# Last row stores moved to the weight queue, and three weight splits moved one step on, in an attention and routed-experts kernel

### What does this kernel compute?

```python
attn_out = _attn_ref(r, k, v, w, u)      # linear attention with decay: 4 x 8 heads, 768 steps, 48 wide
x = attn_out.transpose(0, 2, 1, 3).reshape(3072, 384)
h = np.maximum(x @ w_in, 0.0)            # dense layer, 384 -> 2048 -> 384
x2 = h * h @ w_out
logits = x2 @ w_gate                     # 8 experts, each takes 3072 / 8 = 384 tokens
for idx in np.argsort(-logits.flatten()):    # greedy by logit, under each expert's capacity
    tok, e = idx // 8, idx % 8
    if assigned[tok] < 0 and counts[e] < 384:
        assigned[tok] = e
        counts[e] += 1
for e in range(8):
    mask = assigned == e
    out[mask] = np.maximum(x2[mask] @ w1[e], 0.0) @ w2[e]
```

### What was edited?

The stores of the last block's four row tiles are issued by SyncE, ahead of the loads of the expert weights on its queue, each after ScalarE's copy of it; ScalarE only copies. In the first dense block the splits of chunks 5, 6 and 7 are made at the end of steps 7, 9 and 11 (before: 6, 8 and 10), on both ScalarE and VectorE.

```diff
         def chunk_at(s, att, moe, post):
 
             if moe and not post:
-                return {1: 2, 3: 3, 5: 4, 6: 5, 8: 6, 10: 7}.get(s)
+                return {1: 2, 3: 3, 5: 4, 7: 5, 9: 6, 11: 7}.get(s)
             return None
...
             sp.wait_ge(st_x2, 16 * (EARLY + 1))
             sp.wait_ge(st_half_hi, 16 * (SPLIT * NF1 + 1))
             sp.wait_ge(st_half_lo, 16 * (SPLIT * NF1 + 1))
+            for b in range(BATCH):
+                sp.wait_ge(row_done, EARLY + b + 1)
+                sp.dma_start(x2_dram[b * SEQ + (NC - 1) * CHUNK:b * SEQ + NC * CHUNK, :],
+                             x2last[b]).then_inc(st_last[b % 2], 16)
             for k in range(NE):
                 sp.wait_ge(widx_done, k + 1)
                 row = nc.sync.value_load(widx[0:1, k:k + 1], min_val=0, max_val=(NE - 1) * 128)
...
             for b in range(BATCH):
                 act.wait_ge(x2_mm, EARLY + b + 1)
                 copy(x2last[b], x2_bank(b)).then_inc(row_done, 1)
-                act.wait_ge(row_done, EARLY + b + 1)
-                act.dma_start(x2_dram[b * SEQ + (NC - 1) * CHUNK:b * SEQ + NC * CHUNK, :],
-                              x2last[b]).then_inc(st_last[b % 2], 16)
```

### What did one profiled run look like?

How to read it: one execution, slowest core, us unless ns; L and a number is a source line. 1 busy time by engine, 2 the same in 40 slices (tenths; PEclk the granted TensorE clock), 3 DMA queues, 4 the chain that set the end, 5 groups by cost and what they waited for, 6 DMA issues and landing times.

```text
span 808.2 us, 16862 instructions
## 1 busy us (share of the span) xinstructions
PE 790.9 (98%) x6669; PEld 656.8 (81%) x6669; DVE 539.8 (67%) x1278; ACT 275.0 (34%) x519; POOL 179.5 (22%) x169
## 2 busy tenths in 40 slices
PE   9999999999999999999999999988999999999996
PEld 5677777777777777777777888667999999999996
DVE  7888667776677777777776545574867758677321
ACT  3543324333433343334343444311222122221321
POOL 5632232212222222222220040001122221231211
PEclk9999999999999999999999999998999999999999
DMA  8744225666666666666784566327457566664950
GB/s 277 233 134 134 83 94 184 223 209 208 201 210 213 216 198 217 216 217 207 221 260 171 184 207 199 131 93 254 149 227 272 173 229 202 232 247 146 341 217 30
DMA packets 62911, 158.73 MB, mean 196 GB/s; under 512 B 8304, under 2 KB 11632, under 8 KB 62832
## 3 DMA queue, kind: packets, MB, share of 16 engines
q1 hardware_dynamic: 56304, 143.49, 53.1%
q0 software_dynamic: 3072, 9.44, 3.6%
q10 hardware_dynamic: 3456, 4.72, 1.6%
HBM read 106.24 MB, written 51.38 MB: 195 GB/s over the span
## 4 chain that ended last, share of the span: by engine, by line
PE 89%; DVE 5%; DMA 2%; issue 2%; ACT 2%; SPq 0%; POOL 0%; POOLq 0%; ACTq 0%; DVEq 0%
PE ACC L1507 23%; PE U L1494 23%; PE U L1684 13%; PE ACC L1697 12%; PE P L1595 3%; PE P L1375 3%; PE P L1392 2%; PE P L1464 2%; PE ACC L1544 1%; PE P L1384 1%; DMA urow<-in_u 1%; PE P L1476 1%; DVE WL L936 1%; ACT tok L823 1%; DVE HL L1019 1%
## 5 line engine op out<-in xcount | busy, mean ns | idle before, releaser
L1007 DVE TENSOR_TENSOR hr<-hr 128x512 f32<-128x512 f32 x96 | 68.8, 717 | 81.1 <-ACT hr L769 81.1
L1494 PE MATMUL U<-XH,WH 128*128 128x512 f32 x288 | 114.4, 397 | 0.2 <-issue 0.2
L1494 PE MATMUL U<-XH,WL 128*128 128x512 f32 x288 | 113.9, 395 | 0.0
L1494 PE MATMUL U<-XL,WH 128*128 128x512 f32 x288 | 113.7, 395 | 0.0
L769 ACT ACTIVATE hr<-U 128x512 f32<-128x512 f32 x96 | 57.2, 596 | 158.4 <-PE U L1494 158.4
L1507 PE MATMUL ACC<-HH,WH 128*128 128x512 f32 x252 | 105.8, 420 | 0.0
L1507 PE MATMUL ACC<-HL,WH 128*128 128x512 f32 x252 | 100.2, 398 | 0.0
L1507 PE MATMUL ACC<-HH,WL 128*128 128x512 f32 x252 | 100.2, 397 | 0.0
L1035 DVE TENSOR_TENSOR stage<-stage 128x512 fp32r<-128x512 f32 x80 | 70.4, 880 | 22.7 <-ACT stage L749 21.0
L749 ACT ACTIVATE HH<-hr 128x512 fp32r<-128x512 f32 x84 | 53.1, 632 | 85.1 <-DVE hr L1007 85.1
L883 ACT ACTIVATE HH<-U 128x384 fp32r<-128x384 f32 x64 | 31.4, 491 | 146.0 <-PE U L1684 143.0
(11 more groups left out here) (245 smaller groups left out, 1467.2 us busy)
## 6 DMA issues: line engine op xcount, KB each, us to landing
stage<-in_ew SPq DMA_DIRECT2D x80, 256.0 KB, 3.7
split_high<-stage SPq DMA_DIRECT2D x80, 256.0 KB, 2.0
split_low<-stage SPq DMA_DIRECT2D x80, 256.0 KB, 2.5
WH<-split_high SPq DMA_DIRECT2D x40, 512.0 KB, 6.1
WL<-split_low SPq DMA_DIRECT2D x40, 512.0 KB, 6.8
tok<-in_tok SPq DMA_DIRECT2D x24, 640.0 KB, 6.9
rk<-in_rk SPq DMA_DIRECT2D x22, 448.0 KB, 5.8
stage<-in_dw SPq DMA_DIRECT2D x8, 768.0 KB, 6.1
```

The lines of the kernel that those rows point to most:

```text
L1007: tt(hr[:, s % 2, :], hr[:, s % 2, :], hr[:, s % 2, :], ALU.mult).then_inc(sq_done, 1)
L1494: ins = mm(U[s % 2][:, :], w_up((WH, WL)[a], k, s), (XH, XL)[b][:, q, k, :], start=(n == 0), stop=(n == 3 * KT - 1))
```

### How long did it take before?

| what | value |
|---|---|
| time, median of 3 executions | 807.4 us (807.03 to 810.37) |
| profiled execution | 810.05 us, its span 808.2 us |
| TensorE matmul busy | 790.9 us, 98% of the span |
| VectorE busy | 539.8 us, 67% |
| ScalarE and GpSimd busy | 275.0 us (34%) and 179.5 us (22%) |
| TensorE's share of the chain that ended last | 89% |
| first dense block | from about 30 us |
| token indices of the first gather written by VectorE | 541.50 us |
| first matmul of the first expert | 554.89 us |

### What was expected?

The prediction took TensorE to bound the kernel, gaining only where it waits or runs at reduced clock. It summed 807.4 - 3.0 - 3.3 = 801.1 us and predicted 801.3 us, range 798.4 to 804.9.

### What happened to the run time?

The kernel needs nearly the same time, 0.49% less.

With the change the kernel takes 803.88 us (median of 7 executions, 803.68 to 805.14) against 807.4 us before (7 executions on the same chip, 806.63 to 810.37). The ratio is 0.9951, with a 95% interval of 0.9937 to 0.9965: 0.35% to 0.63% faster, some 3.9 us. The forecast gain was 6.1 us.

What follows compares the result with a forecast made beforehand.

Steps and rivals of the forecast that it cites:

- The scaling: First dense block: with the step 6 split moved behind step 7's scaling, TensorE's wait vanishes; 1.5 us counted.
- The clock behind that wait: First dense block: granted clock of 0.83 over ten microseconds around TensorE's wait for the scaling; 1.5 us counted.
- The stores and the gather: Expert entry: stores ahead of the weights bring the first gather 3.5 us earlier; net 3.3 us counted.
- an earlier issue of the last store: Expert entry: stores ahead of weights, ScalarE not stopping to issue them; last store leaves about 1 us earlier.
- a faster landing: Expert entry: the last row store lands about 2.5 us sooner after its issue.
- the best landing of such transfers: Expert entry: such transfers land in 3.1 us at best; the first gather started 5.9 us behind the last store.
- What hangs on the gather: Expert entry: transposes, splits and first expert tile hang on the first gather's 3.5 us; net 3.3 us counted.
- a collision of gathers and late weights: Expert entry: delayed weights eat the gathers' gain; with a split-caused 3 us VectorE holdup, near 808.5 us; slower 0.04.
- the late weights themselves did no harm to the first tile: Expert entry: weights leave about 4 us later but are wanted only after the gathers, at 554.8; may slow gathers a little.
- The clock at the entry: Expert entry: less idle time on TensorE may save some of its reduced clock; no separate size given.

### Why was the prediction right in direction and in where the time went, and too large in both sizes?

The main cause: before, 1 MB of expert weights went out ahead of the last row stores, and the gathers waited for those stores. With only the weights held back behind the row copies, and the stores left where they were, the kernel took 0.27% less (ratio 0.9973), about as with the stores moved and the splits left (0.9974); the stores land in 1.9 us instead of 4.2 to 5.7, and the first gather starts 2.99 us sooner by that order alone. The smaller part is one weight split that stood ahead of a scaling: moved by one step it saves a wait of 1.45 us, and the moved splits were timed at 0.16%. Together 0.42%, for a whole of 0.49% (interval 0.35% to 0.63%).

**The scaling.** The forecast said that the split ahead of it costs TensorE a wait of 1.5 us, which vanishes, with no new one later. So it is: with all three splits moved the scaling ends at 69.0 us instead of 71.9, the wait is in no list, and no later step of that block has a new one. Moving the first of the three alone gave 806.86 us, against 806.80 for all three.

**The clock behind that wait.** The forecast took another 1.5 us for it, from the granted clock of 0.83 in the ten microseconds around it, and took it for every execution. This term was mis-sized. With the stores alone moved the same wait is there (1.47 us), but the clock stays at 1.00 from 58 to 84 us, where the profiled execution before had 0.93. The traces price it: the first gather's indices are written at 541.50 us before, at 540.04 with the wait and full clock, and at 538.51 with the splits alone moved, without the wait. So the reduced clock costs its 1.5 us where it comes, but it comes in some executions and not in others, and the timed gain of the part is 1.3 us (interval 0.3 to 2.3), not 3.0. The profile from which the term was read belongs to an execution of 810.05 us, 2.6 us above the median from which it was subtracted, and its mean clock of 0.991 is as low as the lowest of 35 further executions of that kernel. What sets the clock in one execution and not in another stays open.

**The stores and the gather.** The forecast put the first gather 3.5 us earlier, 1 us by an earlier issue of the last store and 2.5 us by a faster landing. Measured from the writing of its indices it is 3.28 us earlier. The 3.1 us given as the best landing of such transfers was misread, as that line also holds the gathers: the stores alone took 4.2 to 5.7 us. The 2.5 us came true all the same, by luck in the reading: the last store landed in 4.9 us before and in 2.5 us at most with the change. With ScalarE still issuing the stores, and only the weights held, the gather is 2.99 us earlier; so the order of the transfers, not the issuing engine, is what paid. The forecast's 1 us for an earlier issue shrinks to 0.3 us for a reason that it left out: with the change the last store has landed at about 538.7 us, when the indices are written (538.70), and the gather starts 1.18 us behind them and no longer waits for a store.

How the weights held the stores up can be read from the DMA queues of the kernel before, in the four microseconds from 540 to 544 us (q1 carries the weights and q10 the stores; behind the name packets, MB and share of the DMA engines' time; one microsecond each between the dots):

```profile
q1 hardware_dynamic: 59, 0.19, 50.3%
q10 hardware_dynamic: 133, 0.18, 49.5%
...
q1 hardware_dynamic: 68, 0.28, 98.1%
q10 hardware_dynamic: 7, 0.01, 1.8%
...
q10 hardware_dynamic: 165, 0.24, 63.5%
q1 hardware_dynamic: 41, 0.11, 27.3%
...
q10 hardware_dynamic: 245, 0.33, 88.7%
q8 instruction: 1, 0.02, 5.8%
q1 hardware_dynamic: 1, 0.00, 0.1%
```

The four stores have 576 packets, 144 each, and all are issued by 540.4 us. By 542 us only 144 of them have moved, one store of four; the other three follow when the weights run out. The Trainium skill, page "DMA: Bandwidth & Descriptors", section "Queues, rings and completion order", says that each DMA engine takes turns between the queues that have work for it, a packet at a time. Single microseconds are far from equal shares, but over the whole stretch the trace agrees with turns of a larger size: the first load, one store, the second load and then the other stores followed one another with little overlap. That one transfer's part on a DMA engine makes up one turn is inferred from this order and not tested.

**What hangs on the gather.** The forecast kept 3.3 us of the 3.5. This is the other mis-sized term: 2.1 us were timed (0.26%, interval 0.13% to 0.40%). From the index to the first full-width expert matmul, the traces of three kernels with the old order show 15.84, 15.11 and 15.73 us, and of three with the weights behind the row copies 13.95, 14.12 and 12.42 us: 2.1 us less in the mean. Much of the rest went into a new stall. In the old order the gathers started after VectorE's first count of the second search; now the third gather runs at that time, and the count starts 1.3 us later (2.19 us idle ahead of it, against 0.86). In TensorE's program the row transposes stand behind the matmul that waits for that count. The forecast looked for a collision of gathers and late weights; with no weights in flight the stall was still there (2.30 us), and with the third gather held back it was gone (0.86 us), but the later gather cost as much: the first expert matmul came 9.52 us behind the index, against 9.51. That the late weights themselves did no harm to the first tile was right: they are there when it needs them, except where they were held even behind the gathers, where TensorE waited 1.5 us for them.

**The clock at the entry.** The forecast said that less idle time on TensorE may save some of its reduced clock there, and gave it no term of its own. The runs bear it out. Of the 12 executions with the stores alone moved 4 had a mean clock of 0.999, and 5 of the 12 with only the weights held; these nine took 804.0 to 805.3 us, the other fifteen 805.2 to 808.7. With the whole change 6 of 7 had 0.998 or 0.999. None of the 35 executions before was above 0.997, nor was any of the 23 with only splits moved. So part of what the order gained is clock, and a median of such a mixture moves with the number of each kind; how much of the 2.1 us it is, the runs don't separate.

**The sum.** 3.0 and 3.3 us were forecast, 1.3 and 2.1 us were timed for the parts, 3.9 us for the whole. The time, 803.88 us, lies inside the range of 798.4 to 804.9, but near its upper end: it held because it was wide, not because the two mis-sized terms were small. The gain of 0.49% falls just within 0.5%, to which a chance of 0.17 had been given, and not above, to which 0.79 had been given.

### What carries over to other kernels?

When a gather waits for stores, look at what other transfers are already in flight: large loads that are needed later go behind the small stores that are needed first. Here a single wait ahead of the loads did it, with either engine issuing the stores. Then ask what the gather waits for next: here it was its own indices, so that the earlier issue of the stores bought only 0.3 us more. Price a reduced TensorE clock from several executions, not from the profiled one; first see how far that one lies from the median. When a transfer is brought forward, list what ran in the time into which it moves: here a gather brought forward by 3.3 us delayed another engine's step by 1.3 us.

### What did the hardware show that was not expected?

A row gather issued from GpSimd held up a VectorE instruction with which it shares no data. In four traces with the third gather in that place, the count (a TENSOR_SCALAR with an accumulator, its data in PSUM) started 0.47 to 0.61 us behind the end of GpSimd's instruction, after 2.14 to 2.30 us of idle time; with the gather elsewhere the idle time was 0.86 us in each of four traces. By the Trainium skill, page "SBUF — State Buffer", section "Who interferes with whom", VectorE and GpSimd can exclude one another on a shared pair of ports when the VectorE instruction has two SBUF inputs (and the GpSimd instruction reads SBUF) or runs in a two-port mode, and a `tensor_scalar` that writes out its accumulator has no such mode. The count reads its data from PSUM and one scalar from SBUF. By that rule the gather would not hold this count up, and the measurement shows it held up all the same; whether through a port or by another path, such as the semaphore that the count waits for, no run here tells. Other VectorE instructions ran while the first two gathers were under way, and with the third gather held behind the count a VectorE comparison ran beside that gather in 1.00 us, against 0.96 without.

The clock was the other surprise. After the same TensorE wait, of 1.45 to 1.47 us, the granted clock over 58 to 84 us was 0.93 in two traces, of the kernel before and of the one with the weights held, and 1.00 in that with the stores alone moved. At the expert entry it was 0.53 from 548 to 552 us before, and 1.00 with the change, but 0.71 with the stores alone moved, whose TensorE waits there are nearly the same (1.6 us behind the count, against 1.7).
